# Another order of the attention prelude, a later third query unit, and 2 KB pieces for values and MLP weights

**Profile.** One profiled execution on the slowest core, in us unless ns is written; L12 is line 12 of the kernel. 1 busy time (PEld: TensorE's weight loads), 2 busy tenths in 40 slices (PEclk: granted clock), 3 DMA queues, 4 the chain that ended last, 5 costly groups with the idle time before them and its releaser, 6 DMA issues.

```text
span 629.8 us, 11280 instructions
## 1 busy us (share of the span) xinstructions
PE 616.7 (98%) x4750; PEld 573.4 (91%) x4750; DVE 280.4 (45%) x477; ACT 236.1 (37%) x443; POOL 243.4 (39%) x210
## 2 busy tenths in 40 slices
PE   4999999999999999999999999999999999999997
PEld 3699999999999999999888999888999888999886
DVE  7565663534345233656332356332455332455332
ACT  4866553334334424444320344320344420344220
POOL 5584460010004315785720286620286610384000
PEclk9999999999999999999999999999999999999999
DMA  8395310110000014110000410100320100300111
GB/s 349 107 416 191 111 35 0 53 36 2 1 1 1 1 33 168 34 40 29 33 1 0 168 64 5 35 0 17 152 68 1 34 1 21 147 34 2 51 50 50
DMA packets 9314, 40.02 MB, mean 64 GB/s; under 512 B 1184, under 2 KB 1312, under 8 KB 7712
## 3 DMA queue, kind: packets, MB, share of 16 engines
q1 hardware_dynamic: 9120, 39.19, 17.4%
q10 hardware_dynamic: 144, 0.12, 0.1%
HBM read 36.95 MB, written 2.36 MB: 62 GB/s over the span
## 4 chain that ended last, share of the span: by engine, by line
PE 96%; DVE 2%; ACT 1%; DMA 1%; issue 0%; SPq 0%; ACTq 0%
PE banks L797 31%; PE banks L720 28%; PE banks L687 15%; PE banks L707 15%; PE banks L594 1%; PE banks L607 1%; PE banks L645 1%; PE banks L657 1%; DMA q_in<-q_dram 1%; PE banks L623 1%; PE banks L616 1%; ACT banks L925 0%; PE banks L679 0%; PE banks L590 0%; DVE a_pool L1175 0%
## 5 line engine op out<-in xcount | busy, mean ns | idle before, releaser
L720 PE MATMUL banks<-t_form,a_form 128*128 128x288 f32 x768 | 117.7, 295 | 0.0
L797 PE MATMUL banks<-w_hi,eg_hi 128*128 128x512 f32 x288 | 112.1, 389 | 0.0
L797 PE MATMUL banks<-w_hi,eg_lo 128*128 128x512 f32 x288 | 112.1, 389 | 0.0
L797 PE MATMUL banks<-w_lo,eg_hi 128*128 128x512 f32 x288 | 112.0, 389 | 0.0
L720 PEld LDWEIGHTS banks<-t_form,a_form 128*128 128x128 f32 x768 | 107.3, 188 | 0.0
L687 PE MATMUL banks<-x,w_hi 128*128 128x384 f32 x376 | 98.1, 342 | 0.2 <-DVE g_lo L1303 0.2
L720 PE MATMUL banks<-b_form,a_form 128*128 128x288 f32 x576 | 92.0, 295 | 0.0
L1032 ACT ACTIVATE eg_hi<-h 128x1024 fp32r<-128x1024 f32 x36 | 38.2, 1060 | 118.8 <-PE banks L797 118.8
L720 PEld LDWEIGHTS banks<-b_form,a_form 128*128 128x128 f32 x576 | 81.8, 188 | 0.2
L687 PEld LDWEIGHTS banks<-x,w_hi 128*128 128x128 f32 x376 | 67.3, 188 | 1.6 <-issue 0.9
L1301 DVE SCALAR_TENSOR_TENSOR banks<-g_full,consts,banks 128x384 f32<-128x384 f32 x48 | 29.9, 622 | 80.2 <-ACT g_full L1070 80.1
(11 more groups left out here) (115 smaller groups left out, 837.7 us busy)
## 6 DMA issues: line engine op xcount, KB each, us to landing
a_raw<-w_dram SPq DMA_DIRECT2D x16, 512.0 KB, 3.2
w_lo_full<-w_dram SPq DMA_DIRECT2D x4, 2048.0 KB, 8.6
v_buf<-vwin_dram SPq DMA_DIRECT2D x6, 512.0 KB, 7.8
w_raw<-w_in_dram SPq DMA_DIRECT2D x3, 1024.0 KB
w_raw<-w_out_dram SPq DMA_DIRECT2D x3, 1024.0 KB
q_in<-q_dram SPq DMA_DIRECT2D x6, 384.0 KB, 5.6
out_dram<-acc SPq DMA_DIRECT2D x6, 256.0 KB, 2.0
v_tok<-vtok_dram SPq DMA_DIRECT2D x1, 1280.0 KB, 8.5
```

The costliest lines, as they stand in the source:

```text
L720: mm = e.matmul(bank_of(u, which), w, m, start=start and k == 0 and j == 0, stop=k == KB // 2 - 1 and j == 2, skip_group_check=True)
L797: mm = e.matmul(bank, a[:, f, :], w[:, f, :], start=(f == 0 and j == 0), stop=(f == E_BLOCKS - 1 and j == 2))
```

**Starting point.**

- time, median of 3 runs: 631.77 us (630.96 to 632.02)
- the profiled execution: 631.96 us, of which the span is 629.8 us
- TensorE busy: 616.7 us, 98% of the span
- VectorE, ScalarE, GpSimd busy: 280.4 us, 236.1 us, 243.4 us
- DMA: 40.02 MB, mean 64 GB/s
- granted TensorE clock: 1.00
- TensorE's wait for the first queries (line 590): 6.3 us
- TensorE's wait for pooled keys (line 607): 2.0 us
- its other waits in the list: 0.7, 0.5, 0.2 and 0.2 us
- DMA in the stretches 5 to 10, 10 to 15, 15 to 20, 20 to 25 us: 430, 400, 354, 13 GB/s

**Reference program.**

```python
def _attn_ref(q, k, v):                       # q, k, v: 2 x 8 x 576 x 64
    q_d, k_d, v_d = (t.reshape(B, H, 144, 4, D).mean(axis=3) for t in (q, k, v))
    out_up = np.repeat(sm_attn(q_d, k_d, v_d), 4, axis=2)        # pooled attention
    scores = np.where(np.abs(pos[:, None] - pos[None, :]) < 4, scale * q @ k.T, -1e9)
    return out_up + softmax(scores) @ v                          # plus a local band

def _moe_ref(x, w_in, w_out, s, b):           # x: 1152 x 512, d_ff 2048
    r = np.maximum(x @ w_in, 0.0)
    return (s * (r * r) + b) @ w_out

def _moe2_ref(x, domain_probs, w1, w2):       # 4 experts, 512 -> 1024 -> 512
    p = domain_probs / (domain_probs.sum(-1, keepdims=True) + 1e-9)
    return sum(p[:, e:e + 1] * (np.maximum(x @ w1[e], 0.0) @ w2[e]) for e in range(4))
```

**Patch.** In the prelude TensorE now runs three unused products on zeros first, then the local scores of units 0 and 1, then both units' pooled scores, and the transposes and value products in another order with other PSUM banks; two unused products stand at its end instead of one. VectorE's softmax steps of the two units are interleaved, it copies the pooled values that ScalarE copied, and it spreads half of unit 1's queries, where it had spread half of unit 0's. The queries are loaded ahead of the keys. Unit 2 begins two MLP steps later and unit 3 one step later. The loads of the weight chunks 2 and 3 wait for unit 0's sum instead of unit 2's scores, and chunks 4 and 5 go ahead of unit 3's queries. Block (0, 2) of the weights is split in the prelude. Window values, token values and MLP weights lie in DRAM such that a transfer has contiguous pieces of 2 KB. In the later units VectorE makes the softmax weights behind the step's squared ReLU.

```diff
-BANKS = {0: (0, 1, 4, 0, 0), 1: (2, 3, 4, 2, 6)}
+
+BANKS = {0: (0, 2, 4, (2, 6), 4), 1: (1, 3, 0, (3, 7), 0)}
 V_BANKS = (6, 7)
-POOLED_OUT1, OUT1 = 5, 2
-LATER_BANKS = (6, 7, 6, 6, 6)
-
-UNIT_AT = ((2, -1), (3, 6), (4, F_BLOCKS), (5, F_BLOCKS + 7))
+SPARE_BANK = 6
+LATER_BANKS = (6, 7, 6, (6, 7), 6)
+
+UNIT_AT = ((2, 1), (3, 7), (4, F_BLOCKS), (5, F_BLOCKS + 7))
...
+PRELUDE_SPLITS = ((0, 0), (0, 1), (0, 2), (1, 0), (1, 1))
...
+        table[f - 2] += [b for b in ((2 * j, fb), (2 * j + 1, fb)) if b not in PRELUDE_SPLITS]
...
-            return (win_d if c % 2 == 0 else wout_d)[c // 2]
+            return (win_d if c % 2 == 0 else wout_d)[c // 2].rearrange("b p c -> p b c")
...
+                return e.dma_start(v_of(unit)[:, :, :], vwin_d[unit].rearrange("b p c -> p b c"))
...
-                    e.wait_ge(q_spread, 1)
-                    e.wait_ge(q_spread0, 1)
+                    e.wait_ge(q_spread, 2)
                     e.wait_ge(pooled_q, 2)
...
+            load_q(0).then_inc(ld_q, 16)
             load_third(0)
-            load_q(0).then_inc(ld_q, 16)
+            load_q(1).then_inc(ld_q1, 16)
             load_third(1)
-            load_q(1).then_inc(ld_q1, 16)
             load_third(2)
-            e.dma_start(v_tok[:, :, :], vtok_d).then_inc(ld_vtok, 16)
+            e.dma_start(v_tok[:, :, :], vtok_d.rearrange("j p c -> p j c")).then_inc(ld_vtok, 16)
             load_v(0).then_inc(ld_v, 16)
             load_v(1).then_inc(ld_v1, 16)
             load_q(2).then_inc(ld_q2, 16)
...
-            e.wait_ge(scored, 3)
+            e.wait_ge(x_summed, WINS)
             load_chunk(2)
             load_chunk(3)
 
+            e.wait_ge(scored, 3)
             e.wait_ge(pooled_k0, UNITS_PER_BATCH)
             e.dma_start(k_all[1][:, :, :, :], k_d[1].rearrange("u p h s -> p u h s")).then_inc(ld_k1, 16)
+            load_chunk(4)
+            load_chunk(5)
             load_queries(3)
             load_keys(3)
             load_values(2)
-            load_chunk(4)
-            load_chunk(5)
...
-            e.wait_ge(q_spread, 1)
-            e.wait_ge(q_spread0, 1)
+            e.wait_ge(zero_a, 1)
+            zeros = work0["a_loc"]
+            for i in range(3):
+                e.matmul(banks[:, SPARE_BANK, 0:384], zeros[:, 0:P], zeros[:, 0:384], start=True, stop=True)
+
+
+            e.wait_ge(q_spread, 2)
             e.wait_ge(zero_q, 2)
             e.wait_ge(ld_k0[0], 16)
             e.wait_ge(bf16_done, 2)
             scores(0)
-            pooled_scores(0)
             e.wait_ge(q_spread, 3)
+            e.wait_ge(q_spread1, 1)
             e.wait_ge(zero_q1, 2)
             e.wait_ge(ld_k0[1], 16)
             scores(1)
+            pooled_scores(0)
+            pooled_scores(1)
             turn(0)
-            pooled_scores(1)
+            sum_values()
+
+            turn(1)
+
+            e.wait_ge(ld_v, 16)
+            values(0)
+
+            e.wait_ge(v_pool0, 1)
             pooled_turn(0)
-            sum_values()
-
-            e.wait_ge(at_copied, 1)
-            turn(1)
+
+            e.wait_ge(ld_v1, 16)
+            values(1)
+
+            e.wait_ge(v_pool0, 2)
             pooled_turn(1)
-            e.wait_ge(ld_v, 16)
-            e.wait_ge(atp_copied, 1)
-            values(0)
             pooled_values(0)
-
-            e.wait_ge(at_copied, 2)
             pooled_values(1)
-            e.wait_ge(ld_v1, 16)
-
-            e.wait_ge(atp_copied, 2)
-            values(1)
-
-            e.matmul(banks[:, 4, :], ident, work0["a_loc"][:, 0:512], start=True, stop=True)
+
+            for i in range(2):
+                e.matmul(banks[:, SPARE_BANK, :], ident, work0["a_loc"][:, 0:512], start=True, stop=True)
...
-                for par in range(2 if unit else 1):
+                for par in range(1 if unit == 1 else 2):
                     rows = slice(64 * par, 64 * par + 64)
                     src = loaded_q(unit)[rows].rearrange("p h (g s) -> p (h g) s", s=QS)
                     e.activation(q_of(unit)[rows, :, par, :], src, ACT.Copy).then_inc(q_spread, 1)
...
             spread_queries(0)
             spread_queries(1)
             exps(0)
+            exps(1)
             pooled_exps(0)
-            exps(1)
             copy_turned(0)
             pooled_exps(1)
+            copy_turned(1)
             copy_pooled_turned(0)
-            copy_pooled_v()
-            copy_turned(1)
+            split_high((0, 0))
+            split_high((0, 1))
             copy_pooled_turned(1)
-            split_high((0, 0))
             copy_up(0)
-            split_high((0, 1))
+            split_high((0, 2))
             copy_up(1)
             for b in range(MLP_TILES[0][1]):
                 x_high(b)
             split_high((1, 0))
-            spread_queries(2)
             split_high((1, 1))
 
...
                 for unit, stage in later_units(n):
-                    if stage == 0 and unit > 2:
+                    if stage == 0:
                         spread_queries(unit)
...
-            def maxima(unit):
+                return chained[0]
+
+            def find_max(unit):
+                e.wait_ge(scored, unit + 1)
+                return link(e.tensor_reduce(work_of(unit)["stat_loc"][:, :], s_loc(unit), AX.X, ALU.max))
+
+            def subtract_max(unit, found):
                 s, m = s_loc(unit), work_of(unit)["stat_loc"][:, :]
-                e.wait_ge(scored, unit + 1)
-                link(e.tensor_reduce(m, s, AX.X, ALU.max))
-                e.wait_ge(dve_chain, chained[0])
+                e.wait_ge(dve_chain, found)
                 e.tensor_tensor(s, s, bcast_last(m, SKEYS), ALU.subtract).then_inc(minus_max, 1)
 
-            def pooled_maxima(unit):
+            def find_pooled_max(unit):
+                e.wait_ge(pooled_scored, unit + 1)
+                return link(e.tensor_reduce(work_of(unit)["stat_pool"][:, :], s_pool(unit), AX.X, ALU.max))
+
+            def scale_pooled_max(unit, found):
                 m = work_of(unit)["stat_pool"][:, :]
-                e.wait_ge(pooled_scored, unit + 1)
-                link(e.tensor_reduce(m, s_pool(unit), AX.X, ALU.max))
-                e.wait_ge(dve_chain, chained[0])
+                e.wait_ge(dve_chain, found)
                 e.tensor_scalar(m, m, -SCALE / FACTOR ** 2, None, ALU.mult).then_inc(pooled_max_done, 1)
 
-            def reciprocal_of(m):
-                e.wait_ge(dve_chain, chained[0])
-                link(e.tensor_scalar(m, m, 1e-9, None, ALU.add))
-                e.wait_ge(dve_chain, chained[0])
-                link(e.reciprocal(m, m))
-                e.wait_ge(dve_chain, chained[0])
-
-            def normalise(unit):
+            def sum_exps(unit):
+                e.wait_ge(exp_done, unit + 1)
+                return link(e.tensor_reduce(work_of(unit)["stat_loc"][:, :], s_loc(unit), AX.X, ALU.add))
+
+            def guard(m, made):
+                e.wait_ge(dve_chain, made)
+                return link(e.tensor_scalar(m, m, 1e-9, None, ALU.add))
+
+            def invert(m, made):
+                e.wait_ge(dve_chain, made)
+                return link(e.reciprocal(m, m))
+
+            def weights(unit, made):
                 s, m = s_loc(unit), work_of(unit)["stat_loc"][:, :]
-                e.wait_ge(exp_done, unit + 1)
-                link(e.tensor_reduce(m, s, AX.X, ALU.add))
-                reciprocal_of(m)
                 if unit < 2:
                     e.wait_ge(zero_a, unit + 1)
                 else:
 
                     e.wait_ge(turned, 1 if unit == 2 else unit)
+                e.wait_ge(dve_chain, made)
                 e.tensor_tensor(a_loc_band(unit), s.rearrange("p (w b) k -> p w b k", b=WINS),
                                 bcast_last(m.rearrange("p (w b) -> p w b", b=WINS), SKEYS), ALU.mult).then_inc(normed, 1)
 
-            def pooled_normalise(unit):
+            def guard_pooled(unit):
                 m = work_of(unit)["sum_pool"][:, :]
                 e.wait_ge(pooled_exp, PWINS * (unit + 1))
-                reciprocal_of(m)
+                return link(e.tensor_scalar(m, m, 1e-9, None, ALU.add))
+
+            def pooled_weights(unit, made):
                 if unit >= 2:
                     e.wait_ge(pooled_turned, 1 if unit == 2 else unit)
...
-                    e.wait_ge(local_out, unit + 1)
+                e.wait_ge(local_out, unit + 1)
                 e.wait_ge(up_copied, unit + 1)
...
-                        e.wait_ge(local_out, 2)
...
             e.tensor_copy(mask16[:, :, :], mask).then_inc(bf16_done, 1)
             e.tensor_copy(ident16[:, :], ident).then_inc(bf16_done, 1)
-            e.wait_ge(ld_q, q_loaded(0))
-            e.tensor_copy(q_buf[64:128, :, 1, :], q_in[64:128].rearrange("p h (g s) -> p (h g) s", s=QS)).then_inc(q_spread0, 1)
             pool_third(0)
+            e.wait_ge(ld_q1, 16)
+            e.wait_ge(zero_q1, 1)
```

(126 more changed lines are left out.)

3 lines of the change are left out of this document (removed).

**Effect.** New time over old: 1.0062, so slower.

The changed kernel takes 635.57 us (median of 6, 633.5 to 637.11) where the kernel before takes 631.54 us (median of 6, 630.96 to 632.02): a ratio of 1.0062, 95% interval 1.0048 to 1.0077. It is slower, by 4.0 us, and its runs lie 3.6 us apart where those of before lie 1.1 us apart. The profiled execution is the fastest of the six, 633.5 us with a span of 631.5 us, against a median span of 633.5 us. So its trace shows only part of the loss.

What follows compares the result with a forecast made beforehand. TensorE, busy 98% of the span, bounds the kernel, so only its idle time before and just behind the first up product can shrink. Gains sum to about 1.2 us, giving 630.5 us, range 628.8 to 632.1 us.

Steps and rivals of the forecast that it cites:

- The first up product would start 0.3 to 0.4 us earlier, by a sum of durations: Prelude: the eight sums of values begin near 22.8 us instead of 23.14, giving 0.3 to 0.4 us.
- the first scores near 6.2 us: Front of the prelude: queries land about 0.9 us earlier, but ScalarE's spreading keeps the scores starting near 6.2 us.
- Unit 2's later start fills the hole of 0.74 us: Behind unit 2's pooled scores: its later start fills TensorE's 0.74 us idle time, of which 0.3 us is counted.
- The new hole that was feared, between the first up products: First up products: less foreign work to hide ScalarE's and VectorE's steps, so only 0.3 us of 0.74 us counts.
- The front products take over the slowness of the first products, 0.3 to 0.6 us: Prelude's front: if unused products absorb the first transposes' slowness (1.54 against 0.88 us), 0.3 to 0.6 us come back.
- The pieces of 2 KB shift landings by some tenths, with slack: Loads: smaller 2 KB pieces may shift landings by some tenths of a us, with slack before each first use.
- The way to a slower kernel, unit 3's scores waiting for unit 2's sum: Same MLP step: TensorE waits for unit 2's sum and GpSimd's late splits; some 2.5 us lost, 633.1 us.

Runs made afterwards that it cites:

- the old layout: Changed kernel with values and first MLP's weights laid out and transferred as before, in contiguous runs of 4, 8 and 10 KB per partition; 634.56 us, ratio 1.0047.
- two variants with one and the same prelude: Changed kernel with token values and later loads held back, 633.45 us; and the same with VectorE's old place for the later units' weights, 632.5 us.

**Why the time rose where a small gain was forecast.**

**The main cause.** In the prelude TensorE runs out of instructions. Its program comes in packets of 16 KB on a DMA queue of their own, 37 of them for 9500 matmuls and weight loads, and the prelude's loads fill the DMA engines (364 to 404 GB/s) while the packet for the next stretch is due. In the prelude and the first MLP steps the eight profiled runs, one of each kernel, have nine such stops, of 0.46 to 2.85 us. They stand after 221, 347, 474 or 601 of the trace's matmul records, whatever those products are, and end 2.4 to 2.7 us after a 16 KB packet. In none of the eight runs did a product behind one of these counts start less than 2.3 us after its packet had begun. With the front products removed the changed kernel took 635.24 us, and its slowest run, the profiled one, stopped 2.42 us; with the old layout it took 634.56 us, and a slow run stopped 2.85 us; the kernel before with nothing but the front products added took 635.1 us and stopped 2.71 us. In the three profiled runs in which the token values and all loads behind them were held back until unit 0's scores were done, the first packet came at 8.3 to 9.1 us instead of 10.2 to 13.1 us. The changed kernel with this one wait more had no such stop in its profiled run and took 633.45 us instead of 635.57 us, with intervals that overlap. The kernel before is past record 221 at 13.90 us, 2.8 us after its packet: just in time. The changed order gets there at 11.3 to 12.3 us, because it takes the scores of both units first.

All profiled runs with the new order of the later units take 604.4 to 604.5 us from the first up product to the end, so what makes one of them slower than another lies in the prelude. Of the changed kernel itself only the fastest of six runs was profiled; that the other five stopped longer is inferred from the variants and not seen.

**What a stop costs beside itself.** During or after each profiled stop of 1.6 us and more the granted clock went down to 0.50, the level of 1.2 GHz. The lower clock alone isn't the loss: three runs without the front products had a mean clock of 0.999, which by our estimate (2 x 0.001 x 633 us) is little over 1 us at the lower level, and two of them still took 635.2 us. In the run without the front products the transposes behind the stop then took 1.54 us instead of 0.88 us and the sums of values 3.02 us instead of 1.91 us, 1.8 us together. The first up product, at 26.24 us in the kernel before, started at 29.51 us there and at 29.84 us with the old layout. In the fastest run of the changed kernel, whose two stops were 0.46 and 0.72 us, it started at 27.05 us. With held-back loads and no such stop it still started at 27.19 us, behind a wait of 0.75 us for the token values that were held back.

**The second cause, 0.9 us.** From the first up product to the end of the span the kernel before takes 603.56 us, and the changed kernel and three variants of it take 604.4 to 604.5 us. VectorE makes the weights of units 2 to 5 behind the squared ReLU and the local ones last, so the transposes of each unit start 0.3 us late, four times, of which 0.9 us in all shows at the end. With the weights ahead of the squared ReLU again, the local ones first, the four gaps were gone and this stretch took 603.5 us. The median of the kernel with held-back loads went from 633.45 to 632.5 us; that step alone is within the uncertainty of the medians. Both edits together took 3.1 us off the changed kernel, clear of it, and left 1.2 us of loss.

**Step by step against the prediction.**

- *The first up product would start 0.3 to 0.4 us earlier, by a sum of durations.* It started 0.8 us later in the best run and 3.3 and 3.6 us later in two variants with the stop. The step that failed is the assumption that TensorE always has its next instruction: the sum had no term for it. The start was right, with the first scores near 6.2 us. The page before already held the hint: 0.74 us of "issue" inside one line's products.
- *Unit 2's later start fills the hole of 0.74 us.* The hole was misread. It came after 601 matmul records and ended 2.6 us after another 16 KB packet, at 28.5 us, so it belonged to a count of instructions and not to unit 2. Such a stop appears elsewhere when the program is reordered. The new hole that was feared, between the first up products, came too: TensorE waited 0.55 us for VectorE's low half of the first product's result.
- *The front products take over the slowness of the first products, 0.3 to 0.6 us.* They did that for unit 0's scores in three of six profiled runs, 1.01 us instead of 1.49 us; in the three with held-back loads these took 1.36, 1.49 and 1.39 us. It was worth nothing, since in the changed kernel TensorE then waited 1.68 us for keys and the clock fell again. Taken out of the changed kernel they changed nothing that can be measured (635.24 against 635.57 us); added to the kernel before they cost 3.5 us, with a stop of 2.71 us in the profiled run. Whether the stop is all of these 3.5 us stays open: with the loads held back as well, that kernel still took 635.45 us. Its profiled run has a stop of 2.08 us two blocks further on, and some 2 us more went to products at the lower clock behind it.
- *The pieces of 2 KB shift landings by some tenths, with slack.* The slack was not there: in the changed kernel unit 1's scores wait 1.68 us for a load, and VectorE's part of unit 1's queries stands ahead of the pooled keys. What the pieces themselves cost is not shown. With the old layout unit 1's queries came at 7.3 us instead of 7.7 us and the median was 1.0 us lower, but two variants with one and the same prelude had these queries at 7.9 and 6.6 us, and the medians' intervals overlap.
- *VectorE's new order in the later units.* It had no term in the sum, and it was 0.9 us in every profiled run that had it.
- *The way to a slower kernel, unit 3's scores waiting for unit 2's sum.* It is real, but a wait of 0.2 us and not of 2.5 us, and it stands in the list of the variant with VectorE's old order too. The prediction gave a slower kernel a chance of 0.10, and its range ended at 632.1 us, below the 633.1 us of this way. The slower kernel came for another reason.

The Trainium skill ("Runtime: NRT & Kernel Launch", section on instruction fetch mechanics) says that an engine's instructions are refilled in blocks of 16 KiB, 256 instructions, by a DMA queue of the sequencer's own, and that the cost of crossing a block is mostly hidden. The traces agree with the size (37 packets in 0.61 MB, stops 126 or 127 matmul records apart, that is some 252 instructions with their weight loads). They disagree with "mostly hidden" for this prelude, whose loads keep the DMA at about 400 GB/s: 0.5 to 2.9 us a stop. Full queues are not needed for a short stop: ahead of the 0.74 us of the kernel before, the DMA moved 8 GB/s in the window from 28 to 30 us.

**What stays open.** Why the packet comes 2 us later in one run than in another was not found: 10.2 us in the changed kernel and 12.0 us with the old layout, and, with the same loads, 11.0 us in the kernel before and 13.1 us with the front products added. Where the runs that were not profiled lost their time was not seen. That the loads delay the packet rests on the three profiled runs with held-back loads. Even the runs with a full clock all through don't show a gain: with held-back loads and VectorE's old order, six such runs have a median of 631.98 us against 631.33 us for the kernel before. So no variant of the reordered prelude has a median below that of the kernel before.

**What to carry to other kernels.**

Read a wait named "issue" of half a microsecond or more inside a uniform run of products as a possible lack of instructions: count the instructions up to it, look for the instruction packet some 2.5 us before its end, and see whether loads fill the queues at that time. Such a stop can differ between executions of the same prelude, so one profile isn't enough to rule it out. In a prelude that is full of loads, try to issue first only what the first products need; here that lowered one median by 2.1 us, not clear of its uncertainty, and another not at all. Judge a new order of many small products also by when it crosses the next block of 256 instructions. When steps of an off-path engine are moved behind others "because they have time", compare the start of each consumer in the old trace with their new end: 0.3 us four times was a quarter of this loss.

**What the hardware did that was not expected.**

- TensorE stopped after 221, 347, 474 and 601 matmul records in different kernels, and always went on 2.4 to 2.7 us after the 16 KB packet of the instruction queue.
- The granted clock of a stretch can be listed as 1.00 while the products run at the lower level: before its first recorded change, the kernel before needed 1.49 us for the 96 products that took 1.01 us once the engine had been busy.
- Three unused products on zeros, which run while the engine would be idle, made the kernel before 0.6% slower (1.0035 to 1.0079).
- Two variants with the same prelude had unit 1's queries at 7.9 and 6.6 us, and a stop of 1.62 us after 347 records in the second alone.
